# Eleven bf16 filler matmuls around the last lone unit's transposes in a linear-attention and two-FFN kernel

## The chip, the cores and the metric

The kernel runs on one core of a Trainium2 chip. A core has five engines that run their own instruction streams and meet by semaphores: TensorE (PE; its weight loads are shown apart as PEld), VectorE (DVE), ScalarE (ACT), GpSimd (POOL) and SyncE (SP, which here issues the DMAs). The metric is the device time of one execution in microseconds; the time before is the median of three runs.

## The reference

Three layers follow each other. The first is a gated linear attention, step by step over time t for 16 pairs of batch and head, with a 40x40 state:

```python
C = f_stab * C + i_stab * einsum('bhd,bhe->bhde', vt, kt)
n = f_stab * n + i_stab * kt
h_tilde = einsum('bhde,bhe->bhd', C, qt)
denom = maximum(abs(einsum('bhd,bhd->bh', n, qt)), 1.0)
y[:, :, t] = sigmoid(o_gate[:, :, t]) * h_tilde / denom
```

The second, on x = y as 1536 tokens x 320 features, is `h = x @ w_in; g = h * sigmoid(1.702 * h); g @ w_out` with 2048 hidden features. The third is four experts of 1024 hidden features each, `out += p[:, e] * (relu(x @ w1[e]) @ w2[e])` with p from normalized probabilities.

## The kernel before

The 1536 tokens are 12 units of 128 tokens (NU), in three groups of four units (NG, UPG). Attention of a unit is cut in stages: SCORE (keys by queries, L332), INTER (the state by the queries, L345), STATE (L358), VALUES (weighted values, L366), FINISH on VectorE (the division, which ends with the write of `yatt` at L651 and the semaphore y_done), and TRANSPOSE. In TRANSPOSE, TensorE transposes `yatt` in three pieces (L379 to L381) into a PSUM bank; ScalarE copies that to `xT` as the high part (L497, L498), and VectorE writes the rest as the low part (L601, L602, semaphore xlo_done). The FFN works on such pairs of high and low parts in fp32r.

The first four units run alone ("lone"; the loop over ALONE_SLOTS at L455). For them, the stages of neighbouring units are interleaved by a hand-written table, and the last unit's VALUES and TRANSPOSE end the part. Then a loop over groups (L459) runs `ffn_group`: for each group, 16 up tiles (eight 128x512 matmuls each, L386 to L391) and 16 down tiles, with the stages of the next group's four units laid between them at fixed slots. The first up tile of a group waits for xlo_done of all its four units (L421) and for its weights (wlo_done). The third up tile of a group waits for VectorE's product of the first (L427, g_done; the product is L674, its input is ScalarE's L546). The SCORE of the next group's first unit stands behind the third up tile. The last group runs without attention, and the third layer follows (L463).

TensorE works strictly in the order of its program. PSUM has eight banks. `UPB` is bank0 to bank3. For lone units `state_bank` is bank1 and `x_bank`, into which the transposes go, is bank0; the up tiles of group 0 alternate between bank0 and bank1. VectorE's state update (L628, semaphore state_full) is the only reader of bank1 in the lone part. `ident_b`, a bf16 copy of the identity, is written by ScalarE at the start (L573) and is not read by anything in the kernel before.

Of the kernel before, what the change touches and what calls it, by code (L numbers as in the profile page):

```python
# [32 lines left out]
P = 128  # L33
# [3 lines left out]
UPG = 4  # L37
# [3 lines left out]
HALF = H // 2  # L41
# [50 lines left out]
def build(nc, gates_d, ident_d, probs_d, qk_d, kvo_d, up_d, down_d, floors_d, carries_d, out_d):  # L92
# [3 lines left out]
    def sb(name, shape, dt, at=None):  # L96

        size = int(np.prod(shape[1:])) * mybir.dt.size(dt)
        where = place[0] if at is None else at
        t = nc.alloc_sbuf_tensor_at(name, shape, dt, offset=where)  # L100
        if at is None:
            place[0] += (size + 31) // 32 * 32
        return t, where + (size + 31) // 32 * 32, where
# [4 lines left out]
    for s in range(SLOTS):  # L108
        t, _, at = sb(f"up_lo{s}", [P, 3, FB], F32R)
        up_lo.append(t)  # L110
        up_raw.append(sb(f"up_raw{s}", [P, 3, FB], F32, at)[0])
        t, _, at = sb(f"dw{s}", [P, NF, 2 * DM], F32R)
        dw.append(t)
        dw_raw.append(sb(f"dw_raw{s}", [P, NF, 2 * DM], F32, at)[0])
        dn_hi.append(sb(f"dn_hi{s}", [P, NF, DM], F32R, at)[0])
        dn_lo.append(sb(f"dn_lo{s}", [P, NF, DM], F32R, at + 4 * NF * DM)[0])
        dn_raw.append(sb(f"dn_raw{s}", [P, NF, DM], F32, at + 4 * NF * DM)[0])

    xT, _, _ = sb("xT", [P, 5, NU * P], F32R)

    g_hi, _, g_at = sb("g_hi", [P, 2, NF, FB], F32R)
    g_lo, _, _ = sb("g_lo", [P, 2, NF, FB], F32R)
    gbuf, _, _ = sb("gbuf", [P, 2, FB], F32)
    rest, _, _ = sb("rest", [P // 2, GT], F32)


    qk, _, qk_at = sb("qk", [P, 2, 2, HALF * P], F32)
    negB, _, _ = sb("negB", [P, 2, H * P], F32)
    acc, _, _ = sb("acc", [P, NU, DM], F32, qk_at)
    carB, _, _ = sb("carB", [P, 2, HALF * P], F32)  # L130
    qc, _, _ = sb("qc", [P, HALF * P], F32)
    kvo, _, _ = sb("kvo", [P, 2, 2 * DM + H * V1], F32)
    pT, _, _ = sb("pT", [P, 2, HALF * P], F32)
    kw, _, _ = sb("kw", [P, H, KC], F32)
    yatt, _, _ = sb("yatt", [P, H, D], F32)
    state, _, _ = sb("state", [P, HALF, V1], F32)
    floor, _, _ = sb("floor", [P, H], F32)
    aT, _, _ = sb("aT", [P, NROW], F32)
    wT, _, _ = sb("wT", [P, NROW], F32)
    decay, _, _ = sb("decay", [P, NU, HALF], F32)  # L140
    ident, _, _ = sb("ident", [P, P], F32)
    ident_b, _, _ = sb("ident_b", [P, P], BF16)
    probs, _, _ = sb("probs", [P, NU, NE], F32)
    psumr, _, _ = sb("psumr", [P, NU], F32)
    one, _, _ = sb("one", [1, 1], F32)
# [3 lines left out]
    gates, at, _ = sb("gates", [NROW, 2, P], F32, at)  # L149
    fsum, at, _ = sb("fsum", [NROW, P], F32, at)  # L150
    zeros, at, _ = sb("zeros", [NROW, P], F32, at)
    a_t, at, _ = sb("a_t", [NROW, P], F32, at)
    amax, at, _ = sb("amax", [NROW, P], F32, at)
    negM, at, _ = sb("negM", [NROW, P], F32, at)
    carry, at, _ = sb("carry", [NROW, P], F32, at)
    wsrc, at, _ = sb("wsrc", [NROW, P], F32, at)
    dcol, at, _ = sb("dcol", [NROW, P], F32, at)
    mprev, at, _ = sb("mprev", [NROW, 1], F32, at)
    ends, at, _ = sb("ends", [1, 2, B, H, NCH], F32, at)
    mseq, at, _ = sb("mseq", [1, B, H, NCH], F32, at)  # L160
    mrow, at, _ = sb("mrow", [1, B, NCH, H], F32, at)
    bank = [nc.alloc_psum_tensor(f"bank{i}", [P, 512], F32) for i in range(8)]
    UPB = [bank[0], bank[1], bank[2], bank[3]]
# [5 lines left out]
    def num_banks(q, alone):  # L169

        if not alone:
            return [bank[7], SCO[1]]
        return DNB if q % 2 else NUM

    def state_bank(alone):

        return UPB[1] if alone else SCO[0]

    def x_bank(alone):

        return UPB[0] if alone else bank[7]
# [3 lines left out]
    def sem(name):  # L185
# [21 lines left out]
    p_done, faded, state_full, num_read, y_done, xhi_done, xlo_done, unit_chain = map(  # L207
        sem, ("p_done", "faded", "state_full", "num_read", "y_done", "xhi_done", "xlo_done", "unit_chain"))
# [99 lines left out]
    def _(pe):  # L308
        mm = nc.tensor.matmul

        def rows(half):

            return slice(half * ROW1, half * ROW1 + D)

        def attention(u, q, gg, stage, later, alone):

            s = q % 2
            loads = 2 * gg + q // 2 + 1
            num = num_banks(q, alone)
            v1 = kvo[:, s, DM:DM + H * V1]  # L320
            if stage == SCORE:
                pe.wait_ge(qk_in[s], 32 * loads)
                if later:
                    if alone:
                        pe.wait_ge(p_done, 2 * u)
                    else:
                        pe.wait_ge(state_full, u)
                        pe.wait_ge(num_read, u)
                for j in range(HALF):
                    cols = slice(j * P, (j + 1) * P)  # L330
                    for half in range(2):
                        last = mm(SCO[half][:, cols], qk[rows(half), s, 1, cols], qk[rows(half), s, 0, cols], start=True, stop=True)  # L332
                last.then_inc(sco_done, 1)
            if stage == INTER:
                pe.wait_ge(qc_done, u + 1)
                if later:
                    pe.wait_ge(state_full, u)
                    if not alone:
                        pe.wait_ge(xlo_done, u)
                        pe.wait_ge(p_done, 2 * u + 2)  # L340
                    elif q >= 2:
                        pe.wait_ge(num_read, u - 1)
                for j in range(HALF):
                    for half in range(2):
                        last = mm(num[half][:, j * V1:(j + 1) * V1], qc[rows(half), j * P:(j + 1) * P], state[rows(half), j, :],  # L345
                                  start=j == 0, stop=False, skip_group_check=True)
                last.then_inc(inter_done, 1)
            if stage == STATE:
                pe.wait_ge(kw_done, u + 1)
                if alone:  # L350
                    if later:
                        pe.wait_ge(state_full, u)
                else:
                    pe.wait_ge(p_done, 2 * u + 1)
                for j in range(HALF):
                    for half in range(2):
                        h = half * HALF + j
                        last = mm(state_bank(alone)[half * ROW1:half * ROW1 + KC, j * V1:(j + 1) * V1], kw[:, h, :],  # L358
                                  v1[:, h * V1:(h + 1) * V1], start=True, stop=True)
                last.then_inc(state_done, 1)  # L360
            if stage == VALUES:
                for half in range(2):
                    pe.wait_ge(p_done, 2 * u + half + 1)
                    for j in range(HALF):
                        h = half * HALF + j
                        last = mm(num[half][:, j * V1:(j + 1) * V1], pT[:, half, j * P:(j + 1) * P], v1[:, h * V1:(h + 1) * V1],  # L366
                                  start=False, stop=j == HALF - 1, skip_group_check=True)
                    last.then_inc(num_done, 1)
            if stage == TRANSPOSE:
                if alone:  # L370
                    if later:
                        pe.wait_ge(xlo_done, u)
                else:
                    pe.wait_ge(p_done, 2 * u + 2)
                pe.wait_ge(y_done, u + 1)
                transposes(x_bank(alone), yatt[:, :, :].rearrange("p h d -> p (h d)")).then_inc(xT_done, 1)

        def transposes(dst, src):
            nc.tensor.transpose(dst[:, 0:P], src[:, 0:P], ident[:, :])  # L379
            nc.tensor.transpose(dst[:, P:2 * P], src[:, P:2 * P], ident[:, :])  # L380
            return nc.tensor.transpose(dst[0:DM - 2 * P, 2 * P:3 * P], src[:, 2 * P:DM], ident[:, :])  # L381
# [73 lines left out]
        for slot in range(ALONE_SLOTS):  # L455
            for uq, stage in att_stages(slot, ALONE, ALONE_PITCH):
                attention(uq, uq, 0, stage, uq > 0, True)

        with pe.Fori(0, NG - 1) as g:  # L459
            ffn_group(g, True)  # L460
        ffn_group(NG - 1, False)
# [448 lines left out]
```

## Time and profile before

| | |
|---|---|
| median of 3 runs | 642.85 us (640.56 to 646.01) |
| the profiled execution's own time | 644.42 us |
| its span | 642.6 us (1.82 us lie around it) |
| TensorE busy | 604.1 us (94%) |
| VectorE, ScalarE, GpSimd busy | 254.4, 172.3, 183.6 us |
| chain that ended last | TensorE 88%, VectorE 6%, DMA 2%, ScalarE 1%, issue 1% |

The timeline lists instructions by their start in us from the span's start, with their duration; matmuls are pipelined, so the distance from start to start tells the pace, not the duration. In brackets stands how long the engine was idle before an instruction and what released it. "x16" in a row joins instructions alike; an f32 matmul that is not a transpose appears as two records.

### The profile page before, as it was taken

To read this page: it belongs to the slowest core of one execution; us is meant where nothing else is said; L and a number is where in the kernel's file an instruction comes from. 1 tells how busy PE (TensorE), PEld (TensorE's weight loads), DVE (VectorE), ACT (ScalarE), POOL (GpSimd) and SP (SyncE) were. 2 spreads that over 40 slices of the span, in tenths; PEclk is the share of its full clock that TensorE was granted. 3 is DMA by queue.
4 is the path that set the end of the run, shared out by engine and by line. 5 is a ranking of instruction groups with operands and counts; after the bars stand their busy time and mean duration, and the time that the engine had idled before them with its cause. 6 is when DMAs were issued, how large, how long until landed. Compare 5 with 4: busy or idle time off the path is not lost.

```text
span 642.6 us, 9277 instructions
## 1 busy us (share of the span) xinstructions
PE 604.1 (94%) x3502; PEld 530.4 (83%) x3502; DVE 254.4 (40%) x461; ACT 172.3 (27%) x352; POOL 183.6 (29%) x121
## 2 busy tenths in 40 slices
PE   2685899999999999998999999999989999999998
PEld 2675688887888888886999999999869999999998
DVE  2668243434434354336333333333323333333333
ACT  2353443435434343332111111111021111111110
POOL 3667553524535225664032022311320000000000
PEclk9999999999999999998999999999999999999999
DMA  5685333222330012230011101110200000000012
GB/s 183 203 290 172 99 96 89 59 81 58 94 92 2 0 50 91 90 99 32 1 51 41 50 1 41 50 42 1 67 26 1 1 0 1 1 0 1 1 42 82
DMA packets 13139, 38.25 MB, mean 60 GB/s; under 512 B 1552, under 2 KB 5552, under 8 KB 13104
## 3 DMA queue, kind: packets, MB, share of 16 engines
q1 hardware_dynamic: 13104, 37.75, 18.4%
q8 instruction: 26, 0.43, 0.3%
q14 instruction: 9, 0.07, 0.0%
HBM read 35.68 MB, written 2.06 MB: 59 GB/s over the span
## 4 chain that ended last, share of the span: by engine, by line
PE 88%; DVE 6%; DMA 2%; issue 1%; ACT 1%; SPq 0%; POOL 0%; DVEq 0%; ACTq 0%
PE bank L391 10%; PE bank L390 10%; PE bank L389 10%; PE bank L400 9%; PE bank L399 9%; PE bank L398 9%; PE bank L386 5%; PE bank L387 5%; PE bank L409 4%; PE bank L411 3%; PE bank L410 3%; PE bank L366 3%; DVE yatt L651 2%; PE bank L345 2%; PE bank L414 2%; PE bank L413 2%
## 5 line engine op out<-in xcount | busy, mean ns | idle before, releaser
L593 ACT ACTIVATE g_hi<-bank 128x512 fp32r<-128x512 f32 x96 | 57.4, 598 | 279.3 <-PE bank L391 279.3
L400 PE MATMUL bank<-dn_hi,g_hi 128*128 128x320 f32 x384 | 118.7, 309 | 0.0
L399 PE MATMUL bank<-dn_lo,g_hi 128*128 128x320 f32 x384 | 118.6, 309 | 0.0
L398 PE MATMUL bank<-dn_hi,g_lo 128*128 128x320 f32 x384 | 118.5, 309 | 0.0
L391 PE MATMUL bank<-xT,up_hi 128*128 128x512 f32 (+1 forms) x288 | 113.3, 394 | 2.5 <-issue 2.5
L767 DVE SCALAR_TENSOR_TENSOR g_lo<-bank,g_hi 128x512 fp32r<-128x512 f32 x96 | 66.1, 691 | 123.4 <-ACT g_hi L593 123.2
L390 PE MATMUL bank<-xT,up_lo 128*128 128x512 f32 (+1 forms) x288 | 113.4, 394 | 0.0
L389 PE MATMUL bank<-xT,up_hi 128*128 128x512 f32 (+1 forms) x288 | 113.3, 393 | 0.0
L777 DVE SCALAR_TENSOR_TENSOR acc<-bank,probs,acc 128x320 f32<-128x320 f32 x96 | 52.9, 551 | 101.7 <-PE bank L400 101.7
L398 PEld LDWEIGHTS bank<-dn_hi,g_lo 128*128 128x128 f32 x384 | 72.1, 188 | 0.9
L399 PEld LDWEIGHTS bank<-dn_lo,g_hi 128*128 128x128 f32 x384 | 72.1, 188 | 0.9
L400 PEld LDWEIGHTS bank<-dn_hi,g_hi 128*128 128x128 f32 x384 | 72.1, 188 | 0.0
L825 POOL TENSOR_TENSOR g_lo<-gbuf,g_hi 128x512 fp32r<-128x512 f32 x32 | 41.3, 1293 | 91.9 <-ACT g_hi L551 91.7
L389 PEld LDWEIGHTS bank<-xT,up_hi 128*128 128x128 f32 x288 | 54.9, 191 | 11.9
L390 PEld LDWEIGHTS bank<-xT,up_lo 128*128 128x128 f32 x288 | 54.8, 190 | 12.0
L386 PE MATMUL bank<-xT,up_hi 128*128 128x512 f32 (+1 forms) x144 | 58.7, 408 | 6.0 <-DVE g_lo L767 2.5
L391 PEld LDWEIGHTS bank<-xT,up_hi 128*128 128x128 f32 x288 | 54.8, 190 | 11.6
L387 PE MATMUL bank<-xT,up_lo 128*128 128x512 f32 (+1 forms) x144 | 57.0, 396 | 0.0
L546 ACT ACTIVATE gbuf<-bank 128x512 f32<-128x512 f32 x48 | 28.5, 594 | 93.2 <-PE bank L391 90.1
L674 DVE SCALAR_TENSOR_TENSOR gbuf<-gbuf,bank 128x512 f32<-128x512 f32 x32 | 22.0, 688 | 59.5 <-ACT gbuf L546 59.4
L386 PEld LDWEIGHTS bank<-xT,up_hi 128*128 128x128 f32 x144 | 27.4, 190 | 15.2 <-issue 6.4
L409 PE MATMUL bank<-g_hi,dw 128*128 128x512 f32 x96 | 39.2, 408 | 0.0
(109 smaller groups left out, 727.6 us busy)
## 6 DMA issues: line engine op xcount, KB each, us to landing
up_raw<-up_d SPq DMA_DIRECT2D x12, 768.0 KB, 5.4
negB<-floors_d SPq DMA_DIRECT2D x12, 512.0 KB, 3.6
kvo<-kvo_d SPq DMA_DIRECT2D x12, 488.0 KB, 5.6
dn_raw<-down_d SPq DMA_DIRECT2D x8, 640.0 KB, 3.9
qk<-qk_d SPq DMA_DIRECT2D x24, 160.0 KB
dw_raw<-down_d SPq DMA_DIRECT2D x4, 640.0 KB, 10.4
carB<-carries_d SPq DMA_DIRECT2D x24, 80.0 KB
out_d<-acc SPq DMA_DIRECT2D x2, 640.0 KB, 3.2
```

The lines of the kernel that those rows point to most:

```text
L386: mm(dst[:, :], up_hi[s][:, 2, cols], xT[:, 4, toks], start=True, stop=False)
L387: mm(dst[:, :], up_lo[s][:, 2, cols], xT[:, 4, toks], start=False, stop=False)
L389: mm(dst[:, :], up_hi[s][:, k, cols], xT[:, 2 + k, toks], start=False, stop=False)
L390: mm(dst[:, :], up_lo[s][:, k, cols], xT[:, k, toks], start=False, stop=False)
L391: last = mm(dst[:, :], up_hi[s][:, k, cols], xT[:, k, toks], start=False, stop=k == 1)
L398: mm(dst[:, 0:DM], g_lo[:, par, f, toks], dn_hi[s][:, f, :], start=f == 0, stop=False)
L399: mm(dst[:, 0:DM], g_hi[:, par, f, toks], dn_lo[s][:, f, :], start=False, stop=False)
L400: last = mm(dst[:, 0:DM], g_hi[:, par, f, toks], dn_hi[s][:, f, :], start=False, stop=f == NF - 1)
L409: mm(Y[m][:, :], dw[s][:, f, cols], hi, start=t == 0, stop=False)
L593: go(g_hi[:, j % 2, f, :], UPB[f][:, :], ACT.Relu).then_inc(hi2_done, 1)
L767: v.scalar_tensor_tensor(g_lo[:, j % 2, f, :], UPB[f][:, :], 0.0, g_hi[:, j % 2, f, :].bitcast(F32), ALU.max, ALU.subtract).then_inc(lo2_d ...
L777: v.scalar_tensor_tensor(acc[:, u, :], DNB[k % 2][:, 0:DM], probs[:, u, dyn(2 * r + slot // 2, 1)], acc[:, u, :], ALU.mult, ALU.add).then_ ...
```

## The change

A new helper `fill` issues n matmuls of the bf16 identity by the bf16 identity, repeated four times along the columns (512 columns), into a PSUM bank that nothing reads afterwards before it is written anew. Each starts and stops its own sum. `fill` first waits until all four lone units' state updates are done. It is called twice: with seven matmuls between the last lone unit's wait for xlo_done and its wait for y_done, ahead of its transposes, and with four between the lone part and the loop over groups. Both go to bank1. Nothing is removed, and no other engine's program is changed.

```diff
@@ -370,10 +370,18 @@
                 if alone:
                     if later:
                         pe.wait_ge(xlo_done, u)
+                    if q == UPG - 1:
+                        fill(state_bank(True), 7)
                 else:
                     pe.wait_ge(p_done, 2 * u + 2)
                 pe.wait_ge(y_done, u + 1)
                 transposes(x_bank(alone), yatt[:, :, :].rearrange("p h d -> p (h d)")).then_inc(xT_done, 1)
+
+        def fill(spare, n):
+
+            pe.wait_ge(state_full, UPG)
+            for _ in range(n):
+                mm(spare[:, :], ident_b[:, :], ident_b[:, :].unsqueeze(1).to_broadcast([P, HALF, P]), start=True, stop=True)
 
         def transposes(dst, src):
             nc.tensor.transpose(dst[:, 0:P], src[:, 0:P], ident[:, :])
@@ -456,6 +464,7 @@
             for uq, stage in att_stages(slot, ALONE, ALONE_PITCH):
                 attention(uq, uq, 0, stage, uq > 0, True)
 
+        fill(UPB[1], 4)
         with pe.Fori(0, NG - 1) as g:
             ffn_group(g, True)
         ffn_group(NG - 1, False)
```

TensorE's program before, from the last lone unit's VALUES (L366) over its transposes (L379 to L381) to the entry of the loop and the first up tile (L386), with the semaphores that each instruction waits for:

```order
55 L366 MATMUL bank<-kvo,pT 128x42 x3
56 L379 MATMUL bank<-ident,yatt 128x128 [waits y_done,xlo_done]
57 L380 MATMUL bank<-ident,yatt 128x128
58 L381 MATMUL bank<-ident,yatt 64x128
59 L459 UNCONDITIONAL_BRANCH
60 L459 ISA
61 L386 ISA [waits wlo_done,xlo_done]
62 L386 MATMUL bank<-xT,up_hi_49 128x512
```

The same place after the change; the lines behind the new helper have moved, so that the transposes are L387 to L389, the loop is L468 and the first up matmul L394:

```order
55 L366 MATMUL bank<-kvo,pT 128x42 x3
56 L384 MATMUL bank<-ident_b 128x512 [waits state_full,xlo_done]
57 L384 MATMUL bank<-ident_b 128x512 x6
58 L387 MATMUL bank<-ident,yatt 128x128 [waits y_done]
59 L388 MATMUL bank<-ident,yatt 128x128
60 L389 MATMUL bank<-ident,yatt 64x128
61 L384 MATMUL bank<-ident_b 128x512 [waits state_full]
62 L384 MATMUL bank<-ident_b 128x512 x3
63 L468 UNCONDITIONAL_BRANCH
64 L468 ISA
65 L394 ISA [waits wlo_done,xlo_done]
66 L394 MATMUL bank<-xT,up_hi_49 128x512
```

The wait for xlo_done has gone from the first transpose to the first filler, and the four fillers stand ahead of the entry of the loop, where the wait for the last unit's xlo_done stays.

## Rows read from the trace of the kernel before

**Rows 1.** The page: the span, and TensorE's and the others' busy time (share).
```profile
span 642.6 us, 9277 instructions
...
PE 604.1 (94%) x3502; PEld 530.4 (83%) x3502; DVE 254.4 (40%) x461; ACT 172.3 (27%) x352; POOL 183.6 (29%) x121
```

**Rows 2.** Timeline (start us, us), 58 to 67 us: end of the lone part.
```profile
58.28 3.48 PE L366 MATMUL bank<-kvo,pT 128*128 128x42 f32 x16
...
61.33 0.28 DVE L602 TENSOR_TENSOR xT<-bank,xT 64x128 fp32r<-64x128 f32 x1
...
63.09 1.20 DVE L651 TENSOR_TENSOR yatt<-yatt,floor 128x320 f32<-128x320 f32 x1
...
64.43 0.45 PE L379 MATMUL bank<-ident,yatt 128*128 128x128 f32 x1 [2.67 <-DVE yatt L651]
...
64.89 0.42 PE L381 MATMUL bank<-ident,yatt 128*64 128x128 f32 x1
...
66.35 0.28 DVE L602 TENSOR_TENSOR xT<-bank,xT 64x128 fp32r<-64x128 f32 x1
...
66.79 0.79 PE L386 MATMUL bank<-xT,up_hi 128*128 x1 [1.49 <-DVE xT L602]
```

**Rows 3.** Timeline, TensorE, 67 to 76 us: the first up tiles.
```profile
67.38 0.63 PE L387 MATMUL bank<-xT,up_lo 128*128 x1
...
72.07 0.55 PE L391 MATMUL bank<-xT,up_hi 128*128 x1
72.45 0.39 PE L389 MATMUL bank<-xT,up_hi 128*128 x1
...
74.72 0.39 PE L391 MATMUL bank<-xT,up_hi 128*128 x1
75.04 1.16 PE L332 MATMUL bank<-qk 40*128 40x128 f32 x16
```

**Rows 4.** Windows: us, busy us by engine, granted TensorE clock, DMA share, GB/s.
```profile
core 0: us, PE busy (x) PEld busy (x) DVE busy (x) ACT busy (x) POOL busy (x), PEclk, DMA share, GB/s
...
40.00:50.00 10.00, 9.40 (x77) 9.05 (x75) 8.21 (x6) 4.75 (x11) 10.00 (x7) 1.00 1.04 352
...
66.79:72.40 5.61, 5.61 (x13) 4.44 (x14) 0.69 (x1) 0.60 (x1) 2.67 (x3) 1.00 0.62 191
...
297.80:301.10 3.30, 3.30 (x9) 2.61 (x8) 1.12 (x2) 0.49 (x1) 0.00 (x0) 0.50 0.00 0
```

**Rows 5.** Timeline, 293 to 302 us: VectorE, then TensorE.
```profile
293.46 2.74 DVE L757 TENSOR_TENSOR probs<-probs,psumr 128x48 f32<-128x48 f32 x1
...
297.18 0.50 PE L386 MATMUL bank<-xT,up_hi 128*128 128x512 f32 x1 [2.49 <-DVE g_lo L767]
...
297.81 0.63 PE L389 MATMUL bank<-xT,up_hi 128*128 128x512 f32 x1
...
300.80 0.53 PE L387 MATMUL bank<-xT,up_lo 128*128 128x512 f32 x1
301.16 0.39 PE L389 MATMUL bank<-xT,up_hi 128*128 128x512 f32 x1
```

**Rows 6.** Timeline, TensorE: VALUES of a lone unit, and between FFN tiles.
```profile
44.54 3.48 PE L366 MATMUL bank<-kvo,pT 128*128 128x42 f32 x16
...
83.55 1.88 PE L366 MATMUL bank<-kvo,pT 128*128 128x42 f32 x16
```

**Rows 7.** Timeline, 152 to 156 us: third up tile of group 1.
```profile
153.28 0.50 PE L386 MATMUL bank<-xT,up_hi 128*128 x1 [0.56 <-DVE gbuf L674]
...
155.35 1.16 PE L332 MATMUL bank<-qk 40*128 40x128 f32 x16
```

**Rows 8.** Timeline, 70 to 72 us: ScalarE and VectorE behind the first up tile.
```profile
70.60 0.60 ACT L546 ACTIVATE gbuf<-bank 128x512 f32<-128x512 f32 x1 [4.72 <-PE bank L391]
...
71.23 0.69 DVE L674 SCALAR_TENSOR_TENSOR gbuf<-gbuf,bank 128x512 f32<-128x512 f32 x1 [4.60 <-ACT gbuf L546]
```

## The prediction

> **What bounds the kernel now.** I read the page first: TensorE is busy 604.1 of 642.6 us [rows 1]. So time can only be won where TensorE stands still, or where it works slowly. The timeline of TensorE shows both around 65 us, at the end of the lone part. The last lone unit's VALUES matmuls run from 58.28 to 61.76 us. Then TensorE waits for VectorE: the wait of the first transpose is 2.67 us, ended by the write of yatt (L651), which ends at 64.29 us. The first of three transposes starts at 64.43 us and the third at 64.89; they are out at about 65.1. Then it waits again, 1.49 us, for the low part of xT (L602, which ends at 66.63), and the first up tile starts at 66.79 us [rows 2].
>
> From there TensorE has no gap before 75.04 us, but it is slow at first. From 67.38 to 72.07 us lie 11 matmul starts, 4.69 / 11 = 0.426 us apart; from 72.45 to 74.72 us ten, 0.227 us apart [rows 3]. 512 columns in 0.426 us are 1.2 per ns, so this is the 1.2 GHz level; the other pace is that of the 2.4 GHz level. The granted clock in the windows view doesn't say so: it reads 1.00 from 66.79 to 72.40. But from 297.80 to 301.10 us, where the column reads 0.50, the matmuls from 297.81 to 300.80 us stand (300.80 - 297.81) / 7 = 0.427 us apart, the same pace [rows 4, 5]. I therefore trust the pace and not the column before the first fall. The change of pace inside the step from 72.07 to 72.45 (0.38 us, between 0.426 and 0.227) puts the rise at about 72.40 us.
>
> Two lags can be read. In the lone part's end, 512-column matmuls began at 66.79 and the clock rose at 72.40: **5.6 us**. At 297.18 us TensorE began again after a wait of 2.49 us, fell to the low level, and stepped back between 300.80 and 301.16, at about 301.08: **3.9 us** [rows 3, 5]. What went ahead also matters: from 40 to 50 us TensorE was busy for 9.40 of 10 us, and still the 16 VALUES matmuls took 3.48 us at 44.54 and again at 58.28, where the same 16 take 1.88 us at 83.55 [rows 2, 4, 6]. The many small matmuls of the lone units did not raise the clock.
>
> **The change part by part.** The seven fillers stand behind the last VALUES matmuls. Their two waits (state_full for four units, and xlo_done for the third unit, which ends with the low part of xT at 61.33 + 0.28 = 61.61 us) are over when VALUES ends [rows 2], so they start at 61.76. No row shows a bf16 matmul. The nearest is a 128x512 matmul of the up tiles: 0.427 us apart at the low level, 0.227 at the high [rows 3]. The far upper bound is a plain f32 transpose of 128 columns, (64.89 - 64.43) / 2 = 0.23 us [rows 2], four times that for 512 columns: 0.92 us. I take 0.427, since bf16 should not be dearer than the wider fp32r and the clock starts low.
> - Seven at 0.427 are 2.99 us: the last is done at 64.75. The transposes started at 64.43, so they come 0.32 us later; with a little for the change of operand 0.38. At 0.227 they end at 63.35 and cost nothing; at 0.92 they end at 68.2 and cost 3.8.
> - Nothing but the transposes is queued behind them on TensorE. Their lateness goes through ScalarE and VectorE unchanged: 66.79 - 64.43 = 2.36 us from first transpose to first up tile, so that tile starts at 64.81 + 2.36 = 67.17.
> - The four fillers follow the transposes, which take some 0.68 us to be issued, and so run from 65.49 to 65.49 + 1.71 = 67.20. They fill the wait of 1.49 us and end as xT is ready: cost 0 to 0.03 us here, none at the high level.
> - The extra wait in front of the four is for a semaphore long reached. bank1, which all eleven overwrite, is read last by the state update, over by then; the second up tile overwrites it in order.
>
> The gain is in the first three up tiles. They take 75.04 - 66.79 = 8.25 us to the SCORE of the next unit. At the high level one tile with its start and the step to SCORE takes 155.35 - 153.28 = 2.07 us [rows 7], and 16 more matmuls 16 x 0.227 = 3.64: 5.71 us. So **at most 2.54 us** is to be had, 0.2 us for each matmul that goes from 0.427 to 0.227. Does another wait take it back? The third up tile needs VectorE's product of the first. The activation starts at 70.60, as the first tile ends, and the product ends at 71.23 + 0.69 = 71.92, 1.32 us later [rows 8]; the second tile will take 1.82 us, so 0.5 us are spare. In group 1 this wait shows as 0.56 us [rows 7], but there ScalarE and VectorE first end the group before, which group 0 lacks. Behind it, all is released by TensorE's own work, so I let the gain run to the end.
>
> When does the clock rise? Counted from the first filler at 61.76, lags of 3.9 and 5.6 us give 65.7 and 67.4. The first is ahead of the tile (start 67.17), the second leaves 0.2 us at the low level, worth 0.1. In between lie the transposes, 0.7 us, as the only break. I take a loss of 0.15. Sum: -2.54 + 0.15 + 0.38 = **-2.0 us**. The profiled execution would have a span of 640.6 and a time of 644.42 - 2.0 = 642.4. It stands 1.57 us above the median of the runs shown, 642.85; against that median the forecast is **640.9 us**.
>
> The Trainium skill ("TensorE: Matmul & The Clock Gate", Part 1) says that the chip's activity window runs freely and is not reset by a kernel, so the moment of the rise shifts from run to run. The two lags of the trace agree with that in so far as they differ by 1.7 us, and it is why I keep both ends.
>
> **Rivals.**
> - *The lag starts anew at the four.* If the transposes break the count, dense work begins at 65.49, and the rise comes at 69.4 or 71.1. From 67.17 that leaves 5.2 or 9.2 slow matmuls, 1.0 or 1.8 us. Net gain 2.54 - 0.38 - 1.0 or 1.8: 1.1 or 0.3 us, **641.7 to 642.5 us**. For it: the lone part's transposes and small matmuls raised nothing in ten busy microseconds [rows 4, 6]. Against: the break is short, while the waits in the trace before 66.79 are long. The Trainium skill (same page, Part 4, on transposes in TensorE) says that the full clock doesn't engage for transposes; by it this rival would be the likelier. The trace only shows that transposes did not raise the clock, not that they break a count.
> - *The fillers do not raise the clock: slower.* They multiply an identity by itself, mostly zeros, in a type that the trace doesn't show. If only real tiles count, the rise keeps its 5.6 us behind the first tile, and the price stands alone: 0.38 us, **643.2 us**. It decides once fewer than two of the 13 slow matmuls (0.2 us each) are saved. At the upper bound of the filler's price it would be 646.6.
> - *The gain comes, and the stretch at 294 us moves.* There TensorE waits 2.49 us for VectorE, whose product L757 takes 2.74 us at 293.46, and afterwards runs eight matmuls at the low level, 1.6 us [rows 5]. A shift of 2 us against GpSimd's and the clock's own pace could take this away (another -4.1 us: 636.8) or lengthen it by as much again (645).
>
> **How the numbers follow.** Forecast 0.60, anew 0.20, not raised 0.12, moved stretch 0.08. The runs of before spread from 640.56 to 646.01, so a median is uncertain by 1.5 us or so; the forecast alone is 639.4 to 642.4. For 8 in 10 the range must take in the second rival's price and part of the third: 638.6 to 643.8. A change below 1% (6.4 us) can't be told from none here. All cases but the ends of the third stay inside that, so within 1% gets 0.94, faster 0.03, slower 0.03.
>
> **What would show it.** In the timeline after: seven matmuls from 61.8 us, 0.43 us apart; transposes at about 64.8; four fillers from 65.5; the first tile at about 67.2 with starts 0.23 us apart from the first or second matmul, and SCORE near 73.0 instead of 75.04. Starts 0.43 us apart for five to nine matmuls would be the first rival; thirteen or so, the second. Fillers further apart than 0.43 us would break the price; an idle time ahead of the third tile would break the statement that nothing takes the gain back. If SCORE comes 2 us earlier and the end does not, the loss lies at 290 to 301 us.

## The result and the profile after

Over 20 runs of each, the change has a median of 638.87 us (636.85 to 645.77) and before 644.47 us (640.56 to 647.63): a ratio of 0.9923, with a 95% interval of 0.9902 to 0.9943. Before is slower here than in the three runs shown ahead (642.85). The change is faster by 0.8%, inside the 1% that I called no change, and 638.87 lies in the range of 638.6 to 643.8, near its lower end. The forecast was 2.0 us less than before; the ratio makes it 5.0 us, and with 20 runs of each a difference of 0.8% can be told from none. The profiled execution took 639.4 us. Its span and TensorE's busy time on the page of after (us, share, count), to [rows 1]:

```profile
span 637.6 us, 9299 instructions
...
PE 605.4 (95%) x3513; PEld 530.2 (83%) x3513; DVE 254.0 (40%) x461; ACT 172.2 (27%) x352; POOL 183.4 (29%) x121
```

The end of the lone part in the timeline of after (start us, us), to [rows 2, 3]. The seven fillers start at 61.81 us and the transposes follow at 64.77; the four fillers fill nearly all of the wait, and all first tiles run at the high level from the second matmul on:

```profile
58.42 3.48 PE L366 MATMUL bank<-kvo,pT 128*128 128x42 f32 x16
61.81 3.17 PE L384 MATMUL bank<-ident_b 128*128 128x512 bf16 x7
64.77 0.42 PE L387 MATMUL bank<-ident,yatt 128*128 128x128 f32 x1
...
65.41 1.50 PE L384 MATMUL bank<-ident_b 128*128 128x512 bf16 x4
67.11 0.49 PE L394 MATMUL bank<-xT,up_hi 128*128 x1 [0.20 <-DVE xT L611]
67.44 0.40 PE L395 MATMUL bank<-xT,up_lo 128*128 x1
67.67 0.39 PE L397 MATMUL bank<-xT,up_hi 128*128 x1
...
72.76 1.16 PE L332 MATMUL bank<-qk 40*128 40x128 f32 x16
```

VectorE behind the first tile, to [rows 8]: the product ends at 70.56, and the third tile starts on time at 70.86, without idle time ahead of it:

```profile
69.87 0.69 DVE L683 SCALAR_TENSOR_TENSOR gbuf<-gbuf,bank 128x512 f32<-128x512 f32 x1 [2.92 <-ACT gbuf L555]
...
70.86 0.39 PE L394 MATMUL bank<-xT,up_hi 128*128 x1
```

This stretch earns 75.04 - 72.76 = 2.28 us. But the profiled span is 5.0 us shorter. Where does the rest come from? The same instructions, looked up in both timelines:

| mark on TensorE | before | after | difference |
|---|---|---|---|
| last lone VALUES | 58.28 | 58.42 | +0.14 |
| first up tile | 66.79 | 67.11 | +0.32 |
| SCORE behind the third up tile | 75.04 | 72.76 | -2.28 |
| first tile after the wait for g_lo | 297.18 | 295.04 | -2.14 |
| last down matmul of the expert loop's first pass | 463.23 | 461.06 | -2.17 |
| first up matmul of the second pass | 465.04 | 462.67 | -2.37 |
| second up tile of the second pass | 469.61 | 464.60 | -5.01 |
| span | 642.6 | 637.6 | -5.0 |

The stretch around 295 us, which I feared might move, kept its wait in this execution (2.63 us against 2.49) and its slow matmuls:

```profile
295.04 0.80 PE L394 MATMUL bank<-xT,up_hi 128*128 128x512 f32 x1 [2.63 <-DVE g_lo L776]
```

The other 2.64 us fall between the first and the second up tile of the expert loop's second pass. This loop (`pe.Fori(0, 2)`) runs twice over two experts each; its top is reached by a branch. Before, timeline of TensorE:

```profile
463.23 0.31 PE L400 MATMUL bank<-dn_hi,g_hi 128*128 128x320 f32 x1
465.04 0.47 PE L386 MATMUL bank<-xT,up_hi 128*128 128x512 f32 x1 [1.49 <-issue]
...
466.50 0.39 PE L390 MATMUL bank<-xT,up_lo 128*128 128x512 f32 x1
469.37 0.40 PE L391 MATMUL bank<-xT,up_hi 128*128 128x512 f32 x1 [2.49 <-issue]
469.61 0.40 PE L386 MATMUL bank<-xT,up_hi 128*128 128x512 f32 x1
```

After, the same place:

```profile
461.06 0.31 PE L408 MATMUL bank<-dn_hi,g_hi 128*128 128x320 f32 x1
462.67 0.47 PE L394 MATMUL bank<-xT,up_hi 128*128 128x512 f32 x1 [1.30 <-issue]
...
464.37 0.40 PE L399 MATMUL bank<-xT,up_hi 128*128 128x512 f32 x1
464.60 0.39 PE L394 MATMUL bank<-xT,up_hi 128*128 128x512 f32 x1
```

Before, TensorE stood for 2.49 us in the middle of a tile, after seven matmuls, with nothing to wait for ("issue"). After, this gap is gone. The list of DMA queues on the page of before (packets, MB, share) has transfers of instructions, 0.43 MB / 26 = 16.5 KB each; on the page of after there is one less:

```profile
q8 instruction: 26, 0.43, 0.3%
...
q8 instruction: 25, 0.41, 0.3%
```

In before one of them lies between 462 and 463 us, as the first pass ends, and the next one only between 467 and 468 us, in the gap; the same list, for these two stretches of 1 us:

```profile
q8 instruction: 1, 0.02, 6.0%
...
q8 instruction: 1, 0.02, 5.9%
```

So theory B: the eleven fillers and their weight loads, 22 instructions ahead of the loop, moved the loop's top within the 16.5 KB blocks in which instructions are brought in. By this theory, before, only seven matmuls of the second pass lay in the block that was fetched for the branch; after, the top lies so that a whole tile and more does, and one block less has to be fetched. Theory A, the rival, is that of the prediction: only the clock brings time, and the gap is a chance of the run.

### The profile page after: what moved, and what is told of

It reads as the page before. It is cut to its first block, busy times and chain, and to the rows that moved or that the text cites. A ratio compares the mean times of both kernels' runs of the same rounds, so it can differ in the third digit from the quotient of the medians.

```text
span 637.6 us, 9299 instructions
## 1 busy us (share of the span) xinstructions
PE 605.4 (95%) x3513; PEld 530.2 (83%) x3513; DVE 254.0 (40%) x461; ACT 172.2 (27%) x352; POOL 183.4 (29%) x121
## 4 chain that ended last, share of the span: by engine, by line
PE 90%; DVE 6%; DMA 2%; issue 1%; ACT 0%; SPq 0%; POOL 0%; DVEq 0%; ACTq 0%
PE bank L398 10%; PE bank L397 10%; PE bank L399 10%; PE bank L407 9%; PE bank L408 9%; PE bank L406 9%; PE bank L394 5%; PE bank L395 5%; PE bank L417 4%; PE bank L419 3%; PE bank L418 3%; PE bank L366 3%; DVE yatt L660 2%; PE bank L345 2%; PE bank L422 2%; PE bank L421 2%
## 5 line engine op out<-in xcount | busy, mean ns | idle before, releaser
L397 PEld LDWEIGHTS bank<-xT,up_hi 128*128 128x128 f32 x288 | 54.4, 189 | 11.7
L399 PEld LDWEIGHTS bank<-xT,up_hi 128*128 128x128 f32 x288 | 54.4, 189 | 11.5
L394 PE MATMUL bank<-xT,up_hi 128*128 128x512 f32 (+1 forms) x144 | 58.3, 405 | 4.7 <-DVE g_lo L776 2.6
L866 POOL CAST up_hi<-up_raw 128x1536 fp32r<-128x1536 f32 x8 | 11.7, 1469 | 95.3 <-DMA up_raw<-up_d 95.3
```

Source lines behind the costliest of these rows:

```text
L394: mm(dst[:, :], up_hi[s][:, 2, cols], xT[:, 4, toks], start=True, stop=False)
L397: mm(dst[:, :], up_hi[s][:, k, cols], xT[:, 2 + k, toks], start=False, stop=False)
L399: last = mm(dst[:, :], up_hi[s][:, k, cols], xT[:, k, toks], start=False, stop=k == 1)
```

## Experiments

All ratios are to the kernel before, run in the same round, with 95% intervals. The fillers' results are read nowhere, so that no experiment here leaves out a part of the computation.

**e1_small and e8_small_again: as many instructions, hardly any work.** Both are the same kernel; the fillers are 32 columns wide instead of 512.

```diff
-                mm(spare[:, :], ident_b[:, :], ident_b[:, :].unsqueeze(1).to_broadcast([P, HALF, P]), start=True, stop=True)
+                mm(spare[:, 0:32], ident_b[:, :], ident_b[:, 0:32], start=True, stop=True)
```

> The change with its eleven fillers cut from 512 to 32 columns, at the same two places: as many TensorE instructions as the change, but hardly any work. Theory A (all of the gain comes from the clock at the first up tiles): thirteen or so first-tile matmuls stay 0.427 us apart, SCORE of the next unit at about 75.0 to 75.2 us, and the time is that of before (ratio 1.000). Theory B (about half of the gain comes from where the expert loop's top now lies in TensorE's instruction stream): the slow tiles stay too, but the 2.49 us gap ahead of the eighth matmul of the loop's second pass (469.37 us in the trace of before) is gone, and the time falls by 2.5 us (ratio 0.996).

Measured: 0.9918 (0.9888 to 0.9947), median 640.34 of 6 runs. The first tiles are slow in the timeline, 0.427 us apart from the second matmul until 72.73, and SCORE comes at 75.43:

```profile
67.03 0.79 PE L394 MATMUL bank<-xT,up_hi 128*128 x1 [1.38 <-DVE xT L611]
...
72.30 0.63 PE L399 MATMUL bank<-xT,up_hi 128*128 x1
72.73 0.49 PE L397 MATMUL bank<-xT,up_hi 128*128 x1
...
75.43 1.16 PE L332 MATMUL bank<-qk 40*128 40x128 f32 x16
```

The gap in the second pass is gone: of "issue" its list of waits (waited for: us in total, times, longest) has only the wait at the loop's top:

```profile
PE bank L394 <- issue: 1.3, 1, 1.3
```

> e1_small once more, for its interval: theory B says 2.5 us less than before (ratio 0.996) with the first tiles slow; the change itself is 1.5 to 2.5 us faster than this.

Measured: 0.9961 (0.9937 to 0.9985), median 641.49 of 12 runs, no gap, nine slow first matmuls in its profile. Theory A, which says 1.000, is outside both intervals. The change without the clock's gain is faster than before; the second value is the one that theory B gave.

The first value, of six runs, is as low as that of the change itself. What the two causes are worth is seen better in runs that are alike in the stretch at 295 us. Each run records its mean granted clock: 0.997 in the profiled executions of before, of the change and of this kernel, where the clock fell behind the wait for g_lo, and 1.000 in that of e6_probs, where it did not. Among the runs with 0.997 the medians are 644.24 us for before (52 runs of the experiments' three rounds), 641.89 for this kernel (11) and 639.45 for the change (22, with e10_after): 2.35 us for the place and 2.44 for the clock of the first tiles, near the 2.64 and 2.28 of the timelines. Of before 6 of 67 runs have 0.999 or 1.000, of this kernel 6 of 18, of the change 10 of 32, and they are 2 to 3 us faster. So, as far as the mean tells, the fall of the clock at 295 us is rarer with the eleven matmuls in front, whatever their width. Why is not shown; a part of the differences between medians comes from it.

**e2_pad4: four small matmuls alone.** Before, with four matmuls ahead of the loop over groups, 32 columns wide by the helper of e1_small.

```diff
+        fill(UPB[1], 4)
         with pe.Fori(0, NG - 1) as g:
```

> The kernel before with only four 32-column bf16 matmuls ahead of the loop over groups: eight more TensorE instructions ahead of the expert loop, no raised clock. Theory B says that the gap stays but moves: in the trace of before it stands after seven matmuls of the second pass, and four matmuls with their weight loads in front must bring it to after three; its length stays near 2.5 us plus the four matmuls (0.9 us) that no longer run ahead of it, and the time is that of before or up to 0.9 us more (ratio 1.000 to 1.0015). If the gap is a chance of the run and not a place in the stream (rival), it is found after seven matmuls again, elsewhere, or not at all.

Measured: 1.004 (1.0017 to 1.0064), median 647.32. The gap moved as theory B says, from behind the seventh to behind the third matmul of the second pass, and grew to 3.65 us. What I had not expected stands behind it: the clock fell. The windows of this kernel (us, busy us by engine, granted clock, DMA share, GB/s) show a mean of 0.60 over the next 7 us:

```profile
463.50 0.47 PE L392 MATMUL bank<-xT,up_hi 128*128 128x512 f32 x1 [1.43 <-issue]
463.81 0.39 PE L393 MATMUL bank<-xT,up_lo 128*128 128x512 f32 x1
464.04 0.40 PE L395 MATMUL bank<-xT,up_hi 128*128 128x512 f32 x1
468.09 0.59 PE L396 MATMUL bank<-xT,up_lo 128*128 128x512 f32 x1 [3.65 <-issue]
```

```profile
468.00:475.00 7.00, 6.91 (x20) 5.39 (x20) 1.29 (x2) 1.20 (x2) 2.54 (x1) 0.60 0.01 2
```

I had given 0 to 0.9 us more than before; the medians differ by 2.7. The fall explains most of that: ten of the twelve runs have a mean clock of 0.992, as the profiled one, and a median of 647.79 us, and the two without it (0.997) took 645.37 and 646.08. Four matmuls that do nothing cost 0.4%, through a place 400 us behind them.

**e4_only7 and e5_only4: one set of fillers each,** at full width. In e4_only7, the change without the four:

```diff
-        fill(UPB[1], 4)
         with pe.Fori(0, NG - 1) as g:
```

In e5_only4, the change without the seven:

```diff
-                    if q == UPG - 1:
-                        fill(state_bank(True), 7)
```

> The change with the seven fillers ahead of the transposes alone, without the four ahead of the loop. First up tile at about 67.0 us after 1.5 us of waiting. If the lag counts from the first filler at 61.8 us and a wait of 1.5 us does no harm, the pace rises at 65.7 to 67.4 us and all first tiles are at 0.227 us. If the wait breaks it, the rise comes 3.9 to 5.6 us behind the first tile (70.9 to 72.6 us), 9 to 13 slow matmuls, and SCORE is no earlier than 74.5. The stream is moved by seven matmuls, so that the gap of the second pass, if it is a place in the stream, stands at the loop's top itself or is gone; time less by 0 to 2.5 us for that alone.

Measured: 1.0001 (0.9978 to 1.0024), median 645.07. The seven are enough for the clock in the profiled execution: the rise falls among the transposes, the wait of 1.49 us that follows does no harm, and SCORE stands at 72.95. The loop's top now waits 5.75 us, and then the clock falls, which takes back all of it:

```profile
62.21 3.17 PE L384 MATMUL bank<-ident_b 128*128 128x512 bf16 x7
...
65.39 0.32 PE L388 MATMUL bank<-ident,yatt 128*128 128x128 f32 x1
65.54 0.27 PE L389 MATMUL bank<-ident,yatt 128*64 128x128 f32 x1
67.30 0.49 PE L394 MATMUL bank<-xT,up_hi 128*128 x1 [1.49 <-DVE xT L610]
...
72.95 1.16 PE L332 MATMUL bank<-qk 40*128 40x128 f32 x16
```

```profile
465.63 0.59 PE L394 MATMUL bank<-xT,up_hi 128*128 128x512 f32 x1 [5.75 <-issue]
```

Its windows, behind that wait (mean granted clock 0.55):

```profile
465.60:472.40 6.80, 6.77 (x18) 5.27 (x18) 0.69 (x1) 0.74 (x2) 2.64 (x1) 0.55 0.01 2
```

In this profile the wait for g_lo is there, but the clock did not fall behind it; the starts go on 0.23 us apart:

```profile
295.10 0.50 PE L394 MATMUL bank<-xT,up_hi 128*128 128x512 f32 x1 [2.52 <-DVE g_lo L775]
295.44 0.40 PE L395 MATMUL bank<-xT,up_lo 128*128 128x512 f32 x1
295.67 0.40 PE L397 MATMUL bank<-xT,up_hi 128*128 128x512 f32 x1
```

> The change with the four fillers ahead of the loop alone, without the seven ahead of the transposes. As many TensorE instructions as in e2_pad4, so the gap of the second pass stands after three matmuls here too (3.65 us there, with a fall of the clock behind it). The fillers start at about 65.4 us and run to 67.1. If the lag counts from them, 3.9 to 5.6 us give a rise at 69.3 to 71.0, 5 to 9 slow first-tile matmuls, and SCORE at 73.8 to 74.7 us, 0.7 to 1.6 us earlier than without fillers. If they do nothing, thirteen slow ones and 75.1. Against e2_pad4, which differs in the fillers' width alone, the time is less by that: 0.7 to 1.6 us.

Measured: 1.0013 (0.9982 to 1.0045), median 645.22; e2_pad4, the same but for the width, has 647.32. By the ratios the width is worth 1.7 us, a little over the 0.7 to 1.6 that I gave; in the profile the clock is also back at the high level sooner behind the gap, at about 471 us against 473. The four raise the clock too, and earlier than either of my lags: one slow step, then 0.26 us and 0.23, a rise at about 68.3, 2.3 us behind the first of the four. The gap stands behind the third matmul, as in e2_pad4.

```profile
66.01 1.91 PE L382 MATMUL bank<-ident_b 128*128 128x512 bf16 x4
67.70 0.77 PE L392 MATMUL bank<-xT,up_hi 128*128 x1
68.29 0.42 PE L393 MATMUL bank<-xT,up_lo 128*128 x1
68.55 0.40 PE L395 MATMUL bank<-xT,up_hi 128*128 x1
```

With no, four, seven and eleven matmuls in front, the gap thus stands behind seven, three, none, and is gone: each matmul in front takes one away behind the branch. This holds in every profile up to here and below: the two of the change and the five others with eleven matmuls in front (e1_small, e8_small_again, e6_probs, e11_probs, e7_all) have no gap and 25 transfers of instructions; before, e2_pad4, e3_dn_later, e4_only7 and e5_only4 have one and 26.

**e9_block and e10_after: a whole block more.** The change with 117 further matmuls of 32 columns (`pad`) in waits of the lone part, 55 ahead of the first unit's INTER and 62 behind the third unit's wait for xlo_done: 256 instructions more than before together with the fillers; beside it, the change again.

```diff
+                if alone and q == 0:
+                    pad(state_bank(True), 55)
...
+                    if q == UPG - 2:
+                        pad(x_bank(alone), 62)
```

> The change with 117 more bf16 matmuls of 32 columns, placed where TensorE waits anyway: 55 ahead of the first unit's INTER, 62 ahead of the third unit's transposes. With the eleven fillers that makes 128 matmuls and 128 weight loads more than before, 256 instructions; the instruction transfers of the page hold 16 KB each, and if an instruction takes 64 bytes that is one transfer. Theory B (place in the stream, counted in blocks of one transfer): the gap of the second pass is back after seven matmuls, about 2.5 us long, while the first tiles stay at 0.227 us; the time is that of before less the clock's 2 us, ratio 0.996 to 0.998, some 2.5 us more than the change. If the gain of the gap hangs on something else (more instructions in front, the fillers as such): no gap, and the time is that of the change, ratio 0.992.

> The change itself, beside e9_block on the same chip: ratio 0.992 to before, 638 to 640 us, no gap behind the loop's top, first tiles at 0.227 us.

Measured: e9_block 0.9981 (0.995 to 1.0012), median 643.02; e10_after 0.9934 (0.9905 to 0.9963), median 639.55. In e9_block the clock is up in time (68.82 to 74.47 us for the first three tiles), and the gap is back, 2.84 us long, behind eight matmuls instead of the seven expected. The kernel is 3.5 us behind e10_after in the medians, where I gave 2.5:

```profile
463.87 0.47 PE L403 MATMUL bank<-xT,up_hi 128*128 128x512 f32 x1 [0.96 <-issue]
...
465.54 0.39 PE L408 MATMUL bank<-xT,up_hi 128*128 128x512 f32 x1
468.76 0.50 PE L403 MATMUL bank<-xT,up_hi 128*128 128x512 f32 x1 [2.84 <-issue]
```

So it is not that more instructions in front help: 128 matmuls in front are all but the same place as none. The one matmul of difference I can't explain. The four kernels make a table of two causes; the ratio of e9_block can't be told from 1:

| ratio to before | gap in the second pass | no gap |
|---|---|---|
| first tiles slow | 1 (before) | 0.9961 (e8_small_again), 0.9918 (e1_small) |
| first tiles fast | 0.9981 (e9_block) | 0.9923, 0.9934 (the change) |

**e3_dn_later: what holds the second transfer back?** Before, with the last block's load of down weights, which SyncE issues at 463.57 us, held back.

```diff
+            if h == NH - 1:
+                sp.wait_ge(up2_done, NF * (m + 3))
             sp.dma_start(dn_raw[s][:, :, :].rearrange("p a n -> p (a n)"), down_d[h]).then_inc(dn_in[s], 16)
```

> The kernel before, with the load of the last block of down weights (dn_raw, issued at 463.57 us in the trace of before) held back until two more groups of up tiles of the loop's second pass are done. Theory B1 (the instructions behind the loop's top come late because their transfer stands behind these 640 KB): the second instruction transfer, at 467.1 us in before, comes soon after the first one (462.4 us), the 2.49 us gap is gone or under 1 us, time less by 1.5 to 2.5 us (ratio 0.996 to 0.998). Theory B2 (the transfer is late whatever else is moved): gap unchanged at about 2.5 us, ratio 1.000.

Measured: 0.9971 (0.9947 to 0.9994), median 643.10. The gap stays behind the seventh matmul and shrinks to 1.49 us:

```profile
470.22 0.39 PE L392 MATMUL bank<-xT,up_lo 128*128 128x512 f32 x1
472.10 0.40 PE L393 MATMUL bank<-xT,up_hi 128*128 128x512 f32 x1 [1.49 <-issue]
```

The list of DMA queues places the two transfers of instructions between 465 and 466 us and between 469 and 470 us: the second still comes about four microseconds behind the first, though the large load is no longer there. Neither theory has it right: by these two profiles the load accounts for about 1 us of the 2.49, and the rest is late without it. What sets that rest stays open.

**e6_probs, e11_probs and e7_all: the wait at 292 us.** The experiments had left one wait of TensorE outside the lone part, with a fall of the clock behind it (the third rival's place). e6_probs and e11_probs are one kernel: the change, with the normalizing of the probabilities moved on VectorE. e7_all is that with the load held back as in e3_dn_later.

```diff
+        dve.wait_ge(probs_in, 16)
+        link(v.tensor_reduce(psumr[:, :], probs[:, :, :], AX.X, ALU.add))
...
+                        ALU.mult).then_inc(probs_ready, 1)
         with dve.Fori(0, NG - 1) as g:
             ffn_group(g, True)
         ffn_group(NG - 1, False)
```

> The change, and VectorE's four instructions that normalize the probabilities (L763 to L766 of the changed kernel) moved from behind the last group to ahead of the loop over groups. Theory: TensorE's wait of 2.63 us at 292.4 us for VectorE's g_lo, and with it the fall of the clock to the low level (eight matmuls, 1.6 us), hang on these instructions; both go, 4.2 us less than the change, 634 to 635.5 us, ratio 0.985 to 0.987. Rival: GpSimd holds VectorE up at its new place too (66.9 us), the first product comes late and the third up tile waits: 1 to 2 us of it are given back.

> e6_probs once more, beside the change: 3.5 to 4.5 us less than the change, ratio to before 0.985 to 0.987, no wait for g_lo at 292 us.

> e6_probs with the load of the last block of down weights held back as in e3_dn_later. In the place that the changed stream has, TensorE found its instructions in time, so holding the load back should give nothing more: equal to e6_probs within 0.5 us. If the wait of 1.3 us at the loop's top also hangs on that load, up to 1 us less.

Measured: e6_probs 0.9862 (0.9828 to 0.9897), median 635.10; e11_probs 0.9872 (0.9822 to 0.9921), median 634.72; e7_all 0.9869 (0.9834 to 0.9903), median 635.29. In the timeline of e6_probs the last of the four instructions takes 0.95 us at its new place, where it took 2.73 us in the change, and VectorE goes on to g_lo at 290.48, where in the change it began at 294.30. No wait for g_lo is left in TensorE's list of waits, and the granted clock over the span is 1.00 where the change has 0.997:

```profile
68.19 0.95 DVE L762 TENSOR_TENSOR probs<-probs,psumr 128x48 f32<-128x48 f32 x1
...
70.37 0.69 DVE L683 SCALAR_TENSOR_TENSOR gbuf<-gbuf,bank 128x512 f32<-128x512 f32 x1 [1.23 <-ACT gbuf L555]
...
290.48 1.96 DVE L775 SCALAR_TENSOR_TENSOR g_lo<-bank,g_hi 128x512 fp32r<-128x512 f32 x3
```

The rival did not come: the product of the first tile ends at 71.06 us, and the third tile starts at 71.36 without idle time. These are the fastest kernels here, about 4 us ahead of the change and 1.3% ahead of before; beside the change in one round, e11_probs is 4.8 us ahead of e10_after, a little more than the 3.5 to 4.5 that I gave. Holding the load back adds nothing where there is no gap, as expected.

## Why the prediction was right, and where it was short

- **The price of the fillers: right.** The seven are (64.77 - 61.81) / 7 = 0.423 us each, forecast 0.427 from the fp32r matmuls. Counted from VALUES, the transposes are 64.77 - 58.42 - (64.43 - 58.28) = 0.20 us later and the first tile 0.18 us, forecast 0.38.
- **The clock: right.** The four fillers take 1.50 us, where four at the low pace would take 3 x 0.427 + 0.63 = 1.91, so the rise falls among them, at about 66.4: a lag of 4.6 us from the first filler, between my 3.9 and 5.6. The three tiles take 72.76 - 67.11 = 5.65 us, the 5.71 of the sum at the high level, with no slow matmul left. Counted from VALUES the step brings 2.42 us, forecast 2.0. In e10_after and e9_block, too, the rise falls among the four, which take 1.36 and 1.33 us.
- **"Nothing takes the gain back": right up to 461 us.** The third tile doesn't wait, and the 2.28 us are still 2.17 at the end of the first pass.
- **First rival: not seen.** Nothing started anew at the transposes: with the seven alone the rise comes among them. And the four alone brought it 2.3 us behind their first, sooner than 3.9. The lags in these profiles go from 2.3 to 5.9 us (e1_small, from the first tile at 67.03), as a moment of the rise that shifts from run to run would have it. So one profile each does not show that seven or four would do in every run.
- **Second rival: wrong.** Identities in bf16, 512 columns wide, raise the clock as tiles do (e4_only7, e5_only4); 32 columns wide they did not (e1_small, e8_small_again, e2_pad4).
- **Third rival: the place was right, the way in part.** In its two profiles the change did not move the wait at 292 us; it took e6_probs to remove it, worth about 4 us, the 4.1 that the rival had named. But the fall of the clock behind the wait is missing in 10 of 32 runs of the change, against 6 of 67 of before, and in 6 of 18 with fillers that do hardly any work, so the shift of 2 us need not be its cause; that stays open.
- **The step that failed:** "Behind it, all is released by TensorE's own work, so I let the gain run to the end." I treated the eleven matmuls as work only. They are also 22 instructions in front of two loops. The sum lacks a term of -2.64 us for the gap. The wait at the loop's top is 0.20 shorter too, but it differs as much between executions (0.93 us in e10_after, the same kernel). The profile of before had the sign of it: on its page the group of L391 showed 2.5 us of idle time ended by "issue" (busy us, mean ns | idle before), on an engine that I had called the bound, and I didn't ask which instruction stood there:

```profile
L391 PE MATMUL bank<-xT,up_hi 128*128 128x512 f32 (+1 forms) x288 | 113.3, 394 | 2.5 <-issue 2.5
```

The Trainium skill ("Runtime: NRT & Kernel Launch", Instruction fetch mechanics) says that instructions come in blocks of 16 KiB or 256 instructions, and that a taken branch breaks the fetching ahead. The trace agrees: 16.5 KB a transfer, a transfer as the branch is reached, and a gap that comes back, within one matmul, after 256 instructions. The Trainium skill also says, in the same section, that crossing a block is mostly hidden. Right behind the branch it cost 2.49 us here, and the measurement decides.

The total came out inside the range because the missing term has the sign of the forecast, the range reached down for the third rival, and before stood 1.6 us higher than in the three runs that I counted from: 0.9923 of 642.85 is 637.9, below the range. That is luck, not a step of the working: with seven fillers instead of eleven the same change would have shown no gain (e4_only7).

## What to carry to other kernels

A matmul added in front of a loop is also code in front of it: on the engine that bounds the kernel, look for idle time ended by "issue" behind each taken branch, and compare a change with a twin that has as many instructions but no work. Fillers that fill a wait raise TensorE's clock at little cost (0.2 us here, with 2.4 us left as gain), but the larger gain may be the wait itself: moving four small VectorE instructions out of a handover brought about 4 us. Before a gain is put down to its purpose, line up the same instructions in both timelines to the end, since half of this one arose some 400 us behind the edit.

## What the runs showed of the hardware that was not expected

- The gap behind the branch follows the place of the loop's top: behind 7, 3 and 0 matmuls it lasts 2.49, 3.65 and 5.75 us (in the last case the wait at the loop's top is in it), and it is absent with eleven matmuls in front. From the loop's first matmul to the first one behind the gap it is 4.33, 4.59 and 4.89 us in before, e2_pad4 and e9_block, so that fewer matmuls ahead of it leave a longer gap. The place is not all: with the load held back it is 3.33 us (e3_dn_later).
- In the profiled executions the clock fell behind the gaps of 3.65 and 5.75 us and not behind those of 2.49 and 2.84 us. Its granted value was 0.60 and 0.55 over some 7 us in e2_pad4 and e4_only7. The length alone does not settle it: behind the wait for g_lo the clock fell in before (2.49 us) and not in e4_only7 (2.52 us). Of before 9 of 67 runs have a mean clock below 0.997, with a median of 646.61 us, and of the change none of 32; a fall behind the gap would do that, but no profile shows it.
- Until the first change of the clock the granted-clock column reads 1.00, though the matmuls' pace is that of the low level; the pace is the safer reading.
- Single executions differ by several microseconds, and one cause is in the lone part. In the profiled execution of e3_dn_later VectorE's fading of the state lasted 12.50 us beside GpSimd's weight work (0.32 us in before), and the first tile started 5 us later than in before:

```profile
53.89 12.50 DVE L625 TENSOR_TENSOR state<-state,decay 128x168 f32<-128x168 f32 x1 [0.28 <-PE bank L347]
```
